# Y stored from ScalarE's queue, slots by rounding, fp16 counts, and slot weights in four transfers

**Trace summary.** How to read it: one execution, slowest core, us unless ns; L and a number is a source line. 1 busy time by engine, 2 the same in 40 slices (tenths; PEclk the granted TensorE clock), 3 DMA queues, 4 the chain that set the end, 5 groups by cost and what they waited for, 6 DMA issues and landing times.

```text
span 1111.9 us, 32672 instructions
## 1 busy us (share of the span) xinstructions
PE 917.9 (83%) x14557; PEld 651.3 (59%) x14557; DVE 489.6 (44%) x999; ACT 319.1 (29%) x560; POOL 61.7 (6%) x76
## 2 busy tenths in 40 slices
PE   4377678777676439999999995889999999999998
PEld 4367667666566337777777784334645455454564
DVE  4997768687863243222223221556062351513400
ACT  1213232323333103222233221445052341513400
POOL 1000000000000011111111102110010100000000
PEclk9998655675665559999999998889999999999999
DMA  9677978786678464868878622110010100000000
GB/s 246 157 192 212 251 205 251 203 232 180 198 209 254 128 262 142 305 225 307 320 267 305 233 74 68 33 29 1 22 36 15 43 1 30 1 15 15 7 23 29
DMA packets 107980, 159.13 MB, mean 143 GB/s; under 512 B 35440, under 2 KB 94832, under 8 KB 103360
## 3 DMA queue, kind: packets, MB, share of 16 engines
q1 hardware_dynamic: 98848, 133.84, 38.3%
q0 software_dynamic: 3520, 10.82, 3.5%
q10 hardware_dynamic: 5472, 12.39, 3.1%
HBM read 163.49 MB, written 40.70 MB: 184 GB/s over the span
## 4 chain that ended last, share of the span: by engine, by line
PE 65%; DVE 11%; DMA 8%; issue 7%; SPq 6%; ACT 4%; POOL 1%; ACTq 0%; DVEq 0%
PE bank L517 15%; PE s_bank L530 11%; PE s_bank L494 10%; PE bank L483 7%; PE bank L530 6%; DMA W<-w_parts 3%; DMA x_homes<-x_rows 3%; PE bank L364 2%; SPq L258 2%; PE bank L401 2%; PE bank L397 2%; SPq L265 2%; PE bank L352 2%; PE bank L375 2%; PE bank L420 2%
## 5 line engine op out<-in xcount | busy, mean ns | idle before, releaser
L517 PE MATMUL bank<-xT,WI 128*128 128x512 f16 x864 | 197.7, 394 | 8.5 <-DVE xT L969 8.5
L517 PEld LDWEIGHTS bank<-xT,WI 128*128 128x128 f16 x864 | 86.6, 101 | 118.2 <-issue 13.4
L494 PE MATMUL s_bank<-W,hT 128*128 128x384 f16 x744 | 126.0, 326 | 10.7 <-DVE hT L954 9.4
L483 PE MATMUL bank<-xsT,W 128*128 128x128 f16 x2232 | 131.6, 221 | 1.1 <-issue 0.6
L483 PEld LDWEIGHTS bank<-xsT,W 128*128 128x128 f16 x2232 | 128.9, 99 | 2.4 <-issue 1.0
L530 PE MATMUL s_bank<-WO,gT 128*128 128x384 f16 x768 | 126.3, 327 | 0.0
L530 PEld LDWEIGHTS s_bank<-WO,gT 128*128 128x128 f16 x768 | 75.1, 98 | 50.0
L494 PEld LDWEIGHTS s_bank<-W,hT 128*128 128x128 f16 x744 | 71.1, 98 | 56.5 <-issue 10.5
L980 DVE TENSOR_TENSOR gT<-g,gT 128x512 f16<-128x512 f32 x96 | 66.4, 692 | 65.7 <-ACT gT L687 65.7
L687 ACT CAST gT<-g 128x512 f16<-128x512 f32 x96 | 59.3, 618 | 81.2 <-DVE g L978 81.2
L978 DVE TENSOR_TENSOR g<-bank,sig 128x512 f32<-128x512 f32 x96 | 65.7, 684 | 21.6 <-ACT sig L683 21.5
(11 more groups left out here) (126 smaller groups left out, 887.2 us busy)
## 6 DMA issues: line engine op xcount, KB each, us to landing
W<-w_parts SPq DMA_DIRECT2D x62, 1536.0 KB
stage<-in_w SPq DMA_DIRECT2D x128, 192.0 KB, 3.6
w_parts<-parts SPq DMA_DIRECT2D x128, 192.0 KB, 2.9
KQ<-in_kq SPq DMA_DIRECT2D x48, 192.0 KB, 5.3
KV<-in_kv SPq DMA_DIRECT2D x24, 384.0 KB, 5.8
y_sorted<-ys ACTq DMA_DIRECT2D x31, 192.0 KB, 4.1
x_rows<-Y_sb SPq DMA_DIRECT2D x96, 48.0 KB, 2.8
x_homes<-x_rows SPq DMA_DIRECT2D x24, 192.0 KB, 4.4
```

The lines of the kernel that those rows point to most:

```text
L483: m = pe.matmul(b[:, f_ * P:(f_ + 1) * P], w1h(j % NW, pw)[:, kd, fi * P:(fi + 1) * P], xsT[:, j % 2, px, kd * P:(kd + 1) * P], start=(kd ...
L494: m = pe.matmul(b[:, 0:DM], hT[:, j % 2, ph, fi * P:(fi + 1) * P], w2h(j % NW, pw)[:, fi, :], start=(fi == 0 and t == 0), stop=(fi == KF - ...
L517: m = pe.matmul(bank[2 + t % 3][:], wi(pw)[:, kd, fi * P:(fi + 1) * P], xT[:, n % 2, px, kd], start=(kd == 0 and i == 0), stop=(kd == KD - ...
```

**Timings so far.**

- median of 3 runs: 1115.98 us (1114.36 to 1116.2)
- the profiled execution: 1113.62 us, span 1111.9 us
- TensorE matmul busy: 917.9 us, 83% of the span
- VectorE busy: 489.6 us, 44%
- ScalarE busy: 319.1 us, 29%
- mean granted clock of TensorE: 0.871 of full speed
- TensorE share of the chain that ended last: 65%
- share of the sync queue in that chain: 6%

**Computes.**

```python
for t in range(S):
    y[:, :, t] = einsum('bhd,bhde->bhe', q[:, :, t], state)
    v_old = einsum('bhde,bhd->bhe', state, k_n[:, :, t])
    state = state + beta[t] * einsum('bhd,bhe->bhde', k_n[:, :, t], v[:, :, t] - v_old)
```

**Modification.** The four stores of each chunk's Y are issued by ScalarE, after the copy of the state, instead of by the sync engine. TensorE's last steps of the attention are written out one by one. The one-hot matrix and the two constant matrices that count it are fp16; GpSimd makes the fp16 constants. A token's slot is found by adding and subtracting 1.5 x 2^23, which rounds, instead of by comparing with all slots and summing. Each load of a slot's weights is issued as four transfers of a quarter each, and the waits count to four times as much.

```diff
+ROUND = 1.5 * 2.0 ** 23
...
-            onehot = sbm("onehot", [P, NT, E])
+            onehot = sbm("onehot", [P, NT, E], F16)
...
-            def store_y(c):                      # sync engine
-                sp.wait_ge(y_out, c + 1)
-                for j in range(HQ):
-                    sp.dma_start(x_v[j, c * C:(c + 1) * C], Y_sb[rows(j), c % 2]).then_inc(x_store[c % 2], 16)
...
-                if c:
-                    store_y(c - 1)
                 for i in low_pieces(c):
                     store_parts(i)
-            store_y(NC - 1)
...
-                sp.dma_start(W16[:, j % NW, layer].rearrange("p s m -> p (s m)").unsqueeze(1),
-                             w16_e[:, bass.ds(expert, 1), layer, :], **how).then_inc(w_load[layer][j % NW], 16)
+                dst = W16[:, j % NW, layer].rearrange("p s m -> p (s m)").unsqueeze(1)
+                for s_ in range(NS):
+                    at = slice(s_ * 2 * HW // NS, (s_ + 1) * 2 * HW // NS)
+                    sp.dma_start(dst[:, :, at], w16_e[:, bass.ds(expert, 1), layer, at], **how).then_inc(w_load[layer][j % NW], 16)
...
-            for k_ in range(NT - 2, NT):
-                logits(k_ - 1)
-                turn_rows(k_)
+            logits(NT - 3)
+            turn_rows(NT - 2)
+            logits(NT - 2)
+            turn_rows(NT - 1)
             logits(NT - 1)
...
-            pe.matmul(bank[0][:, 0:NT * E], upper[:], flat, start=True, stop=True).then_inc(rt_pe, 1)
-            pe.matmul(bank[1][:, 0:NT * E], ones[:], flat, start=True, stop=True).then_inc(rt_pe, 1)
+            pe.wait_ge(halved, 2)
+            pe.matmul(bank[0][:, 0:NT * E], upper16[:], flat, start=True, stop=True).then_inc(rt_pe, 1)
+            pe.matmul(bank[1][:, 0:NT * E], ones16[:], flat, start=True, stop=True).then_inc(rt_pe, 1)
...
+            def store_y(c):                      # ScalarE
+                act.wait_ge(y_out, c + 1)
+                for j in range(HQ):
+                    act.dma_start(x_v[j, c * C:(c + 1) * C], Y_sb[rows(j), c % 2]).then_inc(x_store[c % 2], 16)
...
                 if c + 1 < NC:
                     copy_s(c)
+                if c:
+                    store_y(c - 1)
...
             take_y(NC - 1)
+            store_y(NC - 1)
...
-            dve.tensor_scalar(at_row[:], pos[:], 1.0 / P, None, ALU.mult).then_inc(rt_dve, 1)
+            dve.tensor_scalar(at_row[:], pos[:], 1.0 / P, -(P - 1) / (2 * P), ALU.mult, ALU.add).then_inc(rt_dve, 1)
             dve.wait_ge(rt_dve, 24)
-            dve.tensor_tensor(in_slot[:], wide(at_row[:], IS, 2), wide(jota, IS, 1), ALU.is_ge).then_inc(rt_dve, 1)
+            dve.tensor_scalar(at_slot[:], at_row[:], ROUND, None, ALU.add).then_inc(rt_dve, 1)
             dve.wait_ge(rt_dve, 25)
-            dve.tensor_reduce(at_slot[:], in_slot[:], AX_X, ALU.add).then_inc(rt_dve, 1)
-            dve.wait_ge(rt_dve, 26)
-            dve.tensor_scalar(at_slot[:], at_slot[:], -1.0, None, ALU.add).then_inc(rt_dve, 1)
+            dve.tensor_scalar(at_slot[:], at_slot[:], -ROUND, None, ALU.add).then_inc(rt_dve, 2)
...
+            pool.tensor_copy(ones16[:], ones[:]).then_inc(halved, 1)
+            pool.tensor_copy(upper16[:], upper[:]).then_inc(halved, 1)
```

More of the change, by code:

```diff
@@ L73, in build @@
         iota = sb("iota", [P, P])
+        ones16 = sb("ones16", [P, P], F16)
+        upper16 = sb("upper16", [P, P], F16)
         index = sb("index", [P, 1])
@@ L177, in build @@
         exp_done = sem("exp_done")
+        halved = sem("halved")
         l_copied, slots_ready = sem("l_copied"), sem("slots_ready")
@@ L473, in _ @@
                 pe.wait_ge(xs_lo, j + 1)
-                pe.wait_ge(w_load[0][j % NW], 16 * (j // NW + 1))
+                pe.wait_ge(w_load[0][j % NW], 16 * NS * (j // NW + 1))
                 for h in range(2):
@@ L486, in _ @@
                 b = bank[6 + j % 2]
-                pe.wait_ge(w_load[1][j % NW], 16 * (j // NW + 1))
+                pe.wait_ge(w_load[1][j % NW], 16 * NS * (j // NW + 1))
                 if j >= 2:
```

**Outcome.** The kernel now needs 1.0% less time.

The changed kernel took 1107.13 us as the median of 6 runs (1103.06 to 1110.29), beside 1117.43 us (1114.36 to 1121.13) for the kernel before in the same rounds. The ratio is 0.990, with a 95% interval of 0.9876 to 0.9925: 1.0% faster, 10.3 us between the medians and 11.2 us by the ratio.

A forecast was written before the change was run, and what follows sets the result against it. Bound where Y is stored by a TensorE-ScalarE recurrence and now and then the in-order sync queue; 11 (stores, net) + 1.0 (counts) + 1.5 (rounding) + 1.5 (quarters) = 15 us, 1115.98 to 1101 us; 1089 to 1113 eight times in ten.

The forecast's parts named there:

- the 11.0 us of row-tile waits nearly go: Attention: TensorE's six waits for row tiles before the next chunk, 11.0 us, nearly vanish once ScalarE issues the Y stores.
- 2 us for the last store: End of attention: the last Y store, begun at 370.64 us behind the weight pieces, starts about 2 us sooner.
- 2 us taken back: Attention recurrence: issuing the Y stores on ScalarE costs 2 us of the gain, as ScalarE idles 5.5 us before U.
- The strongest way to a slower kernel: Attention: half of each 3.09 us of stores delays state or conversions, 36 us, about 1137 us; slower given 0.10.
- The small terms: Routing and first gather: fp16 counting 1.0 us, slots by rounding 1.5 us, weights in quarters 1.5 us.
- The count's share: Routing: fp16 makes the first count, 1.01 us, and the second perhaps a third as long, 1.0 us saved together.
- the rounding's: Routing: rounding replaces the 0.94 us compare and a similar reduction by one small operation, saving about 1.5 us.
- The quarters: First gather, 6.87 us: 3 KB instead of 12 KB weight pieces may let it through 1.5 us sooner.
- The last row tiles' steps: End of attention: the new order of the last row tiles is the old order written out, 0 us.

The follow-up runs named there:

- routing alone: Kernel before with fp16 one-hot and counts, slots by rounding and the last row tiles' steps written out: 1117.54 us beside 1118.32 us, ratio 0.9988.

**Why the prediction was right in direction, and its gain too large.**

The forecast was 1101 us, 15 us faster than the 1115.98 us known then; the kernel came out 10.3 us faster between the medians, at 1107.13 us, ratio 0.990 (0.9876 to 0.9925), inside the forecast's range of 1089 to 1113 us. The gain was about a third smaller than forecast.

**The main cause, as forecast, is that the sync queue no longer issues the Y stores.** With that edit alone the kernel took 1110.07 us beside 1118.32 us, ratio 0.9938 (0.9913 to 0.9963), or 6.9 us by the ratio. The mechanism is the forecast's as well: the row tile that TensorE has to transpose leaves that queue sooner.

**Where it acts was wrong.** The forecast counted six waits for row tiles as the gain, wherever they stood in the 24 chunks. As far as the runs tell, the gain comes only from the last four chunks and the tail behind them, up to the routing. In the last four every chunk has two weight pieces to store; before, only every fourth has two and the others one. With only the last five chunks' stores moved the ratio was 0.9932 (0.9904 to 0.9959), the whole effect; with only the other 19 moved it was 0.9988 (0.9966 to 1.001). Ten profiles agree. In the table, the 20th chunk starts with its first product with the state, and the routing with its first maximum; the last column is what TensorE waited for row tiles in between:

| late Y stores issued by | kernel | 20th chunk starts, us | routing starts, us | between, us | row-tile waits in it, us |
|---|---|---|---|---|---|
| sync queue | before | 303.4 | 382.1 | 78.7 | 11.8 |
| sync queue | four transfers alone | 310.0 | 388.1 | 78.1 | 13.7 |
| sync queue | routing alone | 305.5 | 386.5 | 81.0 | 15.1 |
| sync queue | last store alone moved | 308.1 | 385.6 | 77.5 | 15.3 |
| sync queue | early 19 moved | 299.9 | 378.7 | 78.8 | 16.1 |
| ScalarE | stores alone moved | 305.5 | 374.3 | 68.8 | 5.3 |
| ScalarE | whole change, whole transfers | 302.1 | 373.0 | 70.9 | 4.2 |
| ScalarE | whole change | 308.2 | 380.2 | 72.0 | 7.5 |
| ScalarE | stores and row-tile loads moved | 306.6 | 379.1 | 72.5 | 5.1 |
| ScalarE | late five moved | 302.5 | 372.5 | 70.0 | 6.5 |

The stretch takes 78.8 us on average above and 70.8 below, and the two groups do not meet: 8.0 us. TensorE's waits for row tiles in it fall from 14.4 to 5.7 us on average, which accounts for all of it. TensorE's mean granted clock in this stretch (1 is full speed) does not part the groups, with 0.56 to 0.63 above and 0.55 to 0.65 below. The 20th chunk's start spreads over 10 us; it is 305.9 us on average with the early stores on the sync queue and 304.5 us with them on ScalarE. Of the first two kernels compared, the one before reached that chunk at 303.4 us and the changed one at 308.2, and the changed one's slots took 293.3 us against 289.8, which hides most of the gain in their two profiles. The sync queue's timeline of the kernel before (start, us, queue, line, operation) shows a late chunk:

```profile
337.06 2.87 SPq L272 DMA_DIRECT2D x_rows<-Y_sb  x4
339.98 2.21 SPq L265 DMA_DIRECT2D w_parts<-parts  x4
342.23 1.98 SPq L258 DMA_DIRECT2D stage<-in_w  x4
344.25 3.46 SPq L265 DMA_DIRECT2D w_parts<-parts  x4
347.75 1.91 SPq L258 DMA_DIRECT2D stage<-in_w  x4
349.76 0.38 SPq L278 DMA_DIRECT2D x_homes<-x_rows  x1
```

Twenty issues fill 12.6 us (337.06 to 349.66) without a pause, and only then comes the row tile that TensorE has to transpose before the next chunk; in the chain of that kernel its load takes until 354.2 us. Without the four stores the next row tile leaves sooner. In the profile with the Y stores alone moved, three such loads follow each other after 10.5 and 9.8 us (334.76, 345.26, 355.09 us), against 13.1 and 9.8 us (336.64, 349.76, 359.53 us) in the kernel before.

That two weight pieces a chunk are what fills the queue is read from this timeline; no run changed their number.

**The step that failed is "the 11.0 us of row-tile waits nearly go".** The forecast added up TensorE's waits for row tiles from 30 to 365 us and counted each at its full length. The term was given 11 us, with 2 us for the last store and 2 us taken back, and brought 6.9. First, in that window the waits did not nearly go in the changed kernel's profile: 8.9 of 11.0 us were left, 5.2 of them before the 20th chunk. In the two other profiles with all Y stores on ScalarE and the rest of the attention as before, 3.5 and 2.6 us were left. Second, the waits before the 20th chunk brought little. Moving the early stores lowered them from 6.9 to 2.9 us on average, while moving these stores alone gained 1.3 us by the ratio, at most 3.8 by its interval. With the row-tile loads moved to ScalarE too, no such wait was left between 60 and 350 us, and the ratio was 0.9943 (0.992 to 0.9967), no better than with the Y stores alone. What TensorE no longer waited for row tiles it mostly waited for its own instructions: 10.3 and 61.5 us of the two kinds before, 0 and 70.4 us in that run. Third, the longest of these waits stood outside the window, at the attention's end. From 36 us to the routing (waiter <- releaser, total us, times, longest), first in the kernel before, then with the Y stores alone moved:

```profile
PE bank L410 <- DMA x_homes<-x_rows: 18.9, 7, 7.8
...
PE bank L402 <- DMA x_homes<-x_rows: 7.7, 3, 4.2
```

In each the longest is the one at the attention's end, and it shrank from 7.8 to 4.2 us. Of the forecast's 11.0 us, 7.0 lay before the 20th chunk and brought little; the other 4.0 and the 2 us for the last store stand against a stretch that became 8.0 us shorter. That these two errors partly cancel is luck.

**The 2 us that ScalarE's issues were to take back were not seen.** The 96 issues last 72.9 us on ScalarE, but its idle time before each copy of U only fell from 5.5 to 4.1 us, and TensorE's waits for U fell from 6.1 to 4.1 us. With the first 19 chunks' stores there and the rest left, the kernel was no slower, 1110.84 us beside 1112.60. The strongest way to a slower kernel, half of each store's 3.09 us on the recurrence, is thereby out.

**The last store's earlier start came, but its place was not the main thing.** It began 3.2 us after its copy of Y in the kernel before and directly after it in the changed one. With that store alone on ScalarE there were still 24.0 us from the end of the last product with the state to the first maximum, against 24.5 to 25.7 us with all late stores on the sync queue and 20.0 to 22.5 us with all of them on ScalarE. The store of the chunk before it, which waits in the sync queue for its copy of Y, and eight weight stores behind it still kept the row-tile loads back.

**The small terms held.** The routing was to save 2.5 us and saved 19.25 - 16.61 = 2.6 us between first maximum and row order. The count's share is 0.9 us: from the end of the one-hot matrix to the copy of its column sums there were 1.72 us before and are 0.81 now. The two 128x192 counts in one pass take 0.34 and 0.37 us, against 1.01 us for the first in two passes. The remaining 1.7 us are the rounding's. The quarters were to save 1.5 us at the first gather and saved about 1.1: 8.7 and 8.9 us from row order to the first slot's weight load, against 9.8 on average in the eight profiles with whole transfers. In the time neither stands out: with the routing's edits alone the ratio was 0.9988 (0.9964 to 1.0011), with the quarters alone 0.9986 (0.9966 to 1.0006). The last row tiles' steps were the same order written out, worth nothing in the forecast, and were not run apart. Together 6.9 + 2.6 + 1.1 = 10.6 us, beside a measured effect of 10.3 us between the medians and 11.2 by the ratio.

What stays open is whether the quarters cost something later: the slot stage took 290.1 us with them alone and 293.3 us in the whole change's profile, against 289.8 us before. The times speak against a cost of 2 to 3 us: the whole change without the quarters had a ratio of 0.9916 (0.9891 to 0.9942), no lower than the 0.990 with them.

**What to carry to other kernels.**

A queue that issues in program order is full or not stage by stage: look at its timeline in each stretch, and move work off it where it runs without a pause, not where its total is large. Let the window of a table of waits reach to the end of the stage. Before a wait is counted as a gain, look at what else the waiting engine lacks at that point; if its other waits make up much the same total after the first is gone, there is little gain. When one execution differs from the next by more than the edit, sum a fixed stretch over several profiles, and split the edit by place (first chunks, last chunks) rather than by size.

**What the runs showed of the hardware that was not expected.**

TensorE seems to be held up by its own instruction stream in the attention. In the profile of the kernel before, between 60 and 350 us, 32 of its 37 stops of over 0.9 us are put down to "issue", 54.1 us together. Each of these begins a multiple of 254 to 256 TensorE instructions behind the one before it (weight loads and matmuls counted as the trace records them). Each ends 1.2 to 1.8 us after a packet of an instruction queue has landed. That queue moved 1.87 MB in 114 packets of 16.4 KB in the whole kernel, one for every 255 of the 29114 TensorE instructions recorded. With the row-tile loads moved as well it is 37 stops, 67.6 us, and no other kind. No run changed the instruction stream, so the cause is read from these counts alone. One such stop in the middle of a run of 64 small matmuls, from the timeline of TensorE with the Y stores alone moved (start, us, line, operation, [idle before]):

```profile
345.26 0.76 PE L367 MATMUL bank<-X_sb,Tt 32*32 32x48 f32 x54
348.35 0.35 PE L367 MATMUL bank<-X_sb,Tt 32*32 32x48 f32 x10 [2.33 <-issue]
```

The Trainium skill, Runtime: NRT & Kernel Launch, section Instruction fetch mechanics, says that instructions come in blocks of 16 KiB, 256 at a time, and that crossing a block is mostly hidden. The trace agrees with the size and the count. It does not agree that it is hidden here: 54.1 of 290 us.

Four 48 KB stores cost the issuing queue about as much on either engine, 2.52 to 2.87 us on the sync queue in the late chunks and a median of 0.63 us each on ScalarE's. In sum all 96 last 63.7 us on the sync queue in the kernel before and 72.9 us on ScalarE's in the changed one.
